# 64-wide array tiles and a two-unit-deep order for the attention units of a float32 attention and expert kernel

## The edit

The scores are made in products of 64 keys each, so that each uses a 64x64 tile of the array. The inter product multiplies 64x64 states of single heads, and its output, like that of the scores times v, lies in another order: heads 0 to 3 on partitions 0 to 63 and heads 4 to 7 on 64 to 127, over two banks; `w_in` is loaded in the matching order of rows, in two transfers. The state is made and kept for single heads, 128x256 instead of 128x512. q and k are transposed two units ahead, the copy of q moves from VectorE to ScalarE, and TensorE's order within a unit becomes transposes (n + 2), scores (n + 1), inter (n), state (n), scores times v (n). v is loaded apart from q and k, all loops over units are unrolled, and the gate weights are loaded and split within the first MLP block.

```diff
-        qdecT = take("qdecT", [P, 2, PAIRS, C])
+        qdecT = take("qdecT", [P, U * B, PAIRS, C])
         sc = take("sc", [P, 2, 2, PAIRS, C])
         kdec = take("kdec", [P, 2, H, D])
-        kv = take("kv", [P, B, PAIRS, P])
-        kvdec = take("kvdec", [P, B, PAIRS, P])
+        kv = take("kv", [P, B, PAIRS, D])
+        kvdec = take("kvdec", [P, B, PAIRS, D])
         dmask = take("dmask", [P, H, C])
         qpow = take("qpow", [P, PAIRS, C])
-        bank = [ctx.enter_context(nc.psum_tensor(f"bank{i}", [P, 512], F32)) for i in range(8)]
+        banks = ctx.enter_context(nc.psum_tensor("banks", [P, 8, 512], F32))
+        bank = [banks[:, i, :] for i in range(8)]
 
         def heads(b):
-        def diag(t, r):
-            return t[r * D:(r + 1) * D, :, r * D:(r + 1) * D]
+        def mixed():
+            return banks[:, 4:6, 0:2 * C].rearrange("p k (m c) -> p m k c", m=2)
+
+        def x_unit(n, a):
+            tokens = x[:, n // (U * B), a, :, n % (U * B) * P:(n % (U * B) + 1) * P]
+            return tokens.rearrange("p (m k) c -> p m k c", k=2)
+
+        NU = NC * B
...
+            def load_qk(n):
+                if n >= U * B:
+                    sp.wait_ge(q_tr, n - U * B + 1)
+                    sp.wait_ge(k_tr, n - U * B + 1)
+                    sp.wait_ge(kdec_ok, n - U * B + 1)
+                load(n, 0)
+                load(n, 1)
+
+            def load_v(n):
+                if n >= U * B:
+                    sp.wait_ge(state_mm, n - U * B + 1)
+                    sp.wait_ge(av_ok, n - U * B + 1)
+                load(n, 2)
...
-            load(0, 0, 0)
-            load(0, 0, 1)
-            load(0, 0, 2)
-
+            load_qk(0)
             sp.wait_ge(zrow_ok, 1)
             sp.dma_start(skew_dram.ap(), zrow[0:SK, :, :].rearrange("p h w -> p (h w)")).then_inc(skew_out, 16)
-            load(0, 1, 0)
-            load(0, 1, 1)
+            load_qk(1)
...
-            load(0, 1, 2)
-            load_unit(0, 2)
-            load_unit(0, 3)
-            sp.dma_start(wg[:, :, 0:E], w_gate.rearrange("(j p) e -> p j e", p=P),
-                         allow_slow_non_contiguous=True).then_inc(wg_in, 16)
-            sp.dma_start(wg[:, :, E:2 * E], w_ogate.rearrange("(j p) e -> p j e", p=P),
-                         allow_slow_non_contiguous=True).then_inc(wg_in, 16)
-
+            load_v(0)
+            load_qk(2)
+            load_v(1)
             sp.wait_ge(consts_ok, 1)
             sp.dma_start(rows_dram[N:N + 1, :], zero_row[0:1, :]).then_inc(init_out, 16)
-            with sp.Fori(1, NC // U) as i:
-                for sl in range(U * B):
-
-                    sp.wait_ge(state_mm, U * B * (i - 1) + sl + 1)
-                    load_unit(i, sl)
...
-                sp.dma_start(raw_in[:, kt % 2, :, :], w_in.rearrange("(j p) f -> p j f", p=P)[:, :, kt * P:(kt + 1) * P]
-                             ).then_inc(raw_in_in[kt % 2], 16)
+                for c in range(2):
+                    rows = w_in.rearrange("(c j d) f -> c d j f", c=2, d=D)[c, :, :, kt * P:(kt + 1) * P]
+                    sp.dma_start(raw_in[c * D:(c + 1) * D, kt % 2, :, :], rows).then_inc(raw_in_in[kt % 2], 16)
...
-            load_in(0)
+            for n in range(3, NU):
+                load_qk(n)
+                load_v(n - 1)
+                if n == NU - 1:
+                    load_in(0)
+            load_v(NU - 1)
             load_in(1)
             for kt in range(KT):
+                if kt == 2:
+                    sp.dma_start(wg[:, :, 0:E], w_gate.rearrange("(j p) e -> p j e", p=P),
+                                 allow_slow_non_contiguous=True).then_inc(wg_in, 16)
+                    sp.dma_start(wg[:, :, E:2 * E], w_ogate.rearrange("(j p) e -> p j e", p=P),
+                                 allow_slow_non_contiguous=True).then_inc(wg_in, 16)
                 load_out(kt)
...
+            def decay(n):
+                b, sl = n % B, n % (U * B)
+                pool.wait_ge(k_in[sl], 16 * (n // (U * B) + 1))
+                if n >= B:
+                    pool.wait_ge(state_mm, n - B + 1)
+                else:
+                    pool.wait_ge(mask_in, 16 * (P // SK))
+                    pool.wait_ge(tables_ok, 1)
+                nc.gpsimd.tensor_tensor(kdec[:, b, :, :], qkv[:, sl, 1, :].rearrange("p (h d) -> p h d", h=H),
+                                        dmask[:, :, C - 1].unsqueeze(2).broadcast_to([P, H, D]),
+                                        ALU.mult).then_inc(kdec_ok, 1)
+                if n >= B:
+                    pool.wait_ge(kv_ok, n - B + 1)
+                nc.gpsimd.tensor_tensor(kvdec[:, b, :, :], kv[:, b, :, :],
+                                        lpow_c[:, :].unsqueeze(2).broadcast_to([P, PAIRS, D]),
+                                        ALU.mult).then_inc(kvdec_ok, 1)
 
             pool.wait_ge(kv_zero, 1)
-            decay(0, True, False)
-            with pool.Fori(1, NC // U - 1) as i:
-                decay(i, False, False)
-            decay(NC // U - 1, False, True)
-
+            for n in range(NU - B):
+                decay(n)
...
+            def q_back(n):
+                act.wait_ge(q_tr, n + 1)
+                if n >= 2:
+                    act.wait_ge(qk_ok, n - 1)
+                nc.scalar.copy(qT[:, n % 2], heads(0)).then_inc(qT_ok, 1)
+
+            def k_back(n):
+                act.wait_ge(k_tr, n + 1)
+                if n >= 2:
+                    act.wait_ge(qk_ok, n - 1)
+                nc.scalar.copy(kT[:, n % 2], heads(1)).then_inc(kT_ok, 1)
+
+            def x_hi(n):
+                act.wait_ge(av_ok, n + 1)
+                nc.scalar.copy(x_unit(n, 0), mixed()).then_inc(xhi_ok, 1)
...
+                        if kt == KT - 2:
+                            act.wait_ge(wg_in, 32)
+                            nc.scalar.copy(wg_parts[:, :, 0, :], wg[:, :, :]).then_inc(wghi_ok, 1)
...
-            attend(NC // U - 1, False, True)
+            for n in range(2):
+                q_back(n)
+                k_back(n)
+            for n in range(NU):
+                if n >= 1:
+                    x_hi(n - 1)
+                if n + 2 < NU:
+                    q_back(n + 2)
+                    k_back(n + 2)
+                else:
+                    split_in(n + 2 - NU)
+            x_hi(NU - 1)
...
+            def q_decay(n):
+                dve.wait_ge(qT_ok, n + 1)
+                if n >= U * B:
+                    dve.wait_ge(inter_ok, n - U * B + 1)
+                nc.vector.tensor_tensor(qdecT[:, n % (U * B)], heads(0), qpow[:, :, :], ALU.mult).then_inc(qdec_ok, 1)
+
+            def mask_part(n):
                 dve.wait_ge(qk_ok, n + 1)
-                if free:
+                if n >= 2:
                     dve.wait_ge(av_ok, n - 1)
                 for r in range(2):
-                    last = nc.vector.tensor_tensor(sc[:, b, r], heads(2 + r),
+                    last = nc.vector.tensor_tensor(sc[:, n % 2, r], heads(2 + r),
                                                    dmask[:, :, :].rearrange("p (g r) c -> p r g c", r=2)[:, r],
                                                    ALU.mult)
                 last.then_inc(masked, 1)
...
+            def x_lo(n):
+                dve.wait_ge(xhi_ok, n + 1)
+                nc.vector.tensor_tensor(x_unit(n, 1), mixed(), x_unit(n, 0).bitcast(F32), ALU.subtract).then_inc(xlo_ok, 1)
+
+            def state_back(n):
+                b = n % B
+                dve.wait_ge(state_mm, n + 1)
+                dve.wait_ge(kvdec_ok, n + 1)
+                dve.wait_ge(inter_ok, n + 1)
+                nc.vector.tensor_tensor(kv[:, b, :, :], bank[6][:, 0:PAIRS * D].rearrange("p (g d) -> p g d", g=PAIRS),
+                                        kvdec[:, b, :, :], ALU.add).then_inc(kv_ok, 1)
...
-            attend(NC // U - 1, False, True)
+            for n in range(2):
+                q_decay(n)
+            dve.wait_ge(mask_in, 16 * (P // SK))
+            mask_part(0)
+            for n in range(NU):
+                if n >= 1:
+                    x_lo(n - 1)
+                if n + 2 < NU:
+                    q_decay(n + 2)
+                if n + 1 < NU:
+                    mask_part(n + 1)
+                if n < NU - B:
+                    state_back(n)
+                else:
+                    split_in(n + 2 - NU)
+            x_lo(NU - 1)
             mlp(0, True, False)
...
                     last = nc.tensor.transpose(bank[bk][:, g * P:(g + 1) * P], src[:, g * P:(g + 1) * P], ident[:, :])
                 last.then_inc(done, 1)
 
+            def unit_T(n):
+                sl, turn = n % (U * B), n // (U * B) + 1
+                pe.wait_ge(q_in[sl], 16 * turn)
+                if n:
+                    pe.wait_ge(qT_ok, n)
                     pe.wait_ge(qdec_ok, n)
                 transposes(0, qkv[:, sl, 0, :], q_tr)
+                pe.wait_ge(k_in[sl], 16 * turn)
+                if n:
```

(176 more changed lines are left out.)

## The program it belongs to

```python
# q, k, v: (2 batches, 8 heads, 768, 64); block = 64
for b in range(nb):
    intra = np.einsum('bhic,bhjc->bhij', qb, kb) * Dmask[None]
    intra = np.einsum('bhij,bhjd->bhid', intra, vb)
    inter = np.einsum('bhid,bhde->bhie', qb * lam_pow[None], kv_state)
    out[:, :, sl] = intra + inter
    kb_dec = kb * rev_pow[None]
    kv_state = lam_block * kv_state + np.einsum('bhsd,bhse->bhde', kb_dec, vb)
x = out as rows of 512                       # 1536 tokens
h = np.maximum(x @ w_in, 0.0)                # 512 -> 2048
x = h * h @ w_out                            # 2048 -> 512
e_idx = argmax(x @ w_gate)                   # 8 experts
y = relu(x @ w1[e]) @ w2[e], scaled by gate probability and sigmoid(x @ w_output_gate)
```

## Where the time went without the edit

| | |
|---|---|
| median of 3 runs | 573.14 us (572.42 to 575.93) |
| the profiled execution's own time | 571.83 us |
| its span | 570.1 us |
| TensorE busy (multiplies) | 548.1 us, 96% |
| VectorE, ScalarE, GpSimd busy | 265.6, 220.7, 62.0 us |
| mean granted TensorE clock | 0.989 |
| DMA in 10 to 15, 15 to 20, 20 to 30, 30 to 40 us | 215, 218, 198, 160 GB/s |
| first mask multiply on VectorE, its wait for the mask's DMA | 5.9 us |
| attention's last unit: start of its inter product | 70.00 us |

### One profiled run, no edit

How to read it: one execution, slowest core, us unless ns; L and a number is a source line. 1 busy time by engine, 2 the same in 40 slices (tenths; PEclk the granted TensorE clock), 3 DMA queues, 4 the chain that set the end, 5 groups by cost and what they waited for, 6 DMA issues and landing times.

```text
span 570.1 us, 9273 instructions
## 1 busy us (share of the span) xinstructions
PE 548.1 (96%) x2971; PEld 454.2 (80%) x2972; DVE 265.6 (47%) x417; ACT 220.7 (39%) x346; POOL 62.0 (11%) x76
## 2 busy tenths in 40 slices
PE   7899999999999999999999995899999999999994
PEld 6789888888888887888887884788888888888883
DVE  4787764444333222224453348528144537871110
ACT  1222253443332222224343336237255748862221
POOL 2544000000000000000000000311112111221100
PEclk9999999999999999999999997899999999999999
DMA  8987343333020000042212217717338466931000
GB/s 163 203 179 148 90 131 110 78 108 93 18 75 1 0 1 1 1 149 108 74 37 79 104 41 292 238 41 248 111 93 287 156 230 224 331 118 37 25 18 2
DMA packets 68240, 63.34 MB, mean 111 GB/s; under 512 B 41231, under 2 KB 50447, under 8 KB 68178
## 3 DMA queue, kind: packets, MB, share of 16 engines
q1 hardware_dynamic: 65570, 55.36, 32.9%
q0 software_dynamic: 2640, 7.61, 4.0%
HBM read 56.40 MB, written 7.60 MB: 112 GB/s over the span
## 4 chain that ended last, share of the span: by engine, by line
PE 92%; DVE 3%; DMA 2%; issue 1%; ACT 1%; SPq 0%; POOL 0%; DVEq 0%; ACTq 0%; POOLq 0%
PE bank L1020 23%; PE bank L1099 23%; PE bank L1238 16%; PE bank L1225 15%; PE bank L983 6%; PE bank L1055 2%; PE bank L1005 2%; PE bank L1064 2%; PE bank L1044 2%; PE bank L1109 1%; DMA dmask<-decay_rows 1%; DMA lam_sb<-in_lam 1%; DMA decay_rows<-zrow 0%; DVE wexp L777 0%; DVE zrow L673 0%
## 5 line engine op out<-in xcount | busy, mean ns | idle before, releaser
L1020 PE MATMUL bank<-x,win 128*128 (+1 forms) x576 | 139.1, 392 | 0.0
L1099 PE MATMUL bank<-wout,hsplit 128*128 128x512 f32 x576 | 137.4, 389 | 0.0
L1099 PEld LDWEIGHTS bank<-wout,hsplit 128*128 128x128 f32 x576 | 108.1, 188 | 22.5
L1020 PEld LDWEIGHTS bank<-x,win 128*128 128x128 f32 x576 | 107.2, 188 | 22.5 <-issue 0.2
L1238 PE MATMUL bank<-wexp,h2T 128*128 x384 | 96.0, 399 | 0.0
L1225 PE MATMUL bank<-wexp,xsT 128*128 x384 | 94.2, 394 | 0.8 <-DVE xsT L942 0.8
L1225 PEld LDWEIGHTS bank<-wexp,xsT 128*128 128x128 f32 x384 | 70.8, 188 | 15.0 <-issue 1.0
L1238 PEld LDWEIGHTS bank<-wexp,h2T 128*128 128x128 f32 x384 | 70.1, 188 | 13.3
L792 DVE TENSOR_TENSOR hsplit<-sq_h,hsplit 128x512 fp32r<-128x512 f32 x48 | 33.2, 693 | 82.3 <-ACT hsplit L552 82.1
L942 DVE TENSOR_TENSOR h2T<-bank,h2T 128x512 fp32r<-128x512 f32 x32 | 22.1, 692 | 96.9 <-ACT h2T L626 73.6
L552 ACT CAST hsplit<-sq_h 128x512 fp32r<-128x512 f32 x48 | 29.8, 621 | 87.8 <-PE bank L1099 84.0
(11 more groups left out here) (149 smaller groups left out, 439.5 us busy)
## 6 DMA issues: line engine op xcount, KB each, us to landing
raw_e<-in_moe_w SPq DMA_DIRECT2D x64, 512.0 KB, 4.9
raw_in<-in_moe_w_in SPq DMA_DIRECT2D x16, 256.0 KB, 3.2
raw_out<-in_moe_w_out SPq DMA_DIRECT2D x16, 256.0 KB, 2.8
qkv<-in_q SPq DMA_DIRECT2D x12, 256.0 KB, 3.5
qkv<-in_k SPq DMA_DIRECT2D x12, 256.0 KB, 4.4
qkv<-in_v SPq DMA_DIRECT2D x12, 256.0 KB, 4.5
x_rows<-y_sb SPq DMA_DIRECT2D x12, 256.0 KB, 2.2
dmask<-decay_rows SPq DMA_DIRECT2D x4, 128.0 KB, 3.4
```

The lines of the kernel that those rows point to most:

```text
L1020: last = nc.tensor.matmul(bank[kt % 2][:, :], win[:, kt, a, j, :], x[:, blk, c, j, :], start=(j == 0 and (a, c) == THREE[0]), stop=(j == J ...
L1099: last = nc.tensor.matmul(bank[4 + r][:, :], hsplit[:, kt % 2, a, r * P:(r + 1) * P], wout[:, kt, c, :], start=(kt == 0 and (a, c) == THRE ...
```

## Timing with the edit

Faster: a run takes 1.5% less time than it did.

The changed kernel took 564.70 us (median of 4 runs, 563.78 to 565.90) where the kernel before took 572.78 us (4 runs, 571.59 to 575.93): a ratio of 0.9846 with a 95% interval of 0.9817 to 0.9874, faster by 1.5%. The profiled execution of the changed kernel took 565.90 us with a span of 564.2 us.

The account below looks back on a forecast made before the run. TensorE was taken to set the pace in the attention units. About 0.6 us less per unit over some eleven units gave 6 us, the earlier start about 1: 573.1 - 7 = 566 us, range 560 to 575.

Parts of the forecast that it names:

- Inter, forecast 0.44 us less per unit: Attention units, inter product: half the multiplying and four 64x64 tiles side by side, from 0.99 to some 0.55 us.
- State, forecast 0.14 us less: Attention units, state product: 64 columns streamed but sixteen weight loads at 53 ns each, from 1.09 to about 0.95 us.
- Scores, forecast unchanged: Attention units, scores: same arithmetic, four 64x64 tiles with half-wide weights instead of two 64-row tiles, 1.09 us again.
- The order, forecast to start 1 us sooner: Attention start: transposing two units ahead fills the decay mask wait, v and gate weights no longer precede it, about 1 us.
- The danger named, too many small instructions: Scores' 32 loads and multiplies: at 64 ns a pair, units 0.9 us longer, kernel 582 us; slower by over 1%: 0.14.
- DMA, forecast to need 175 GB/s: Attention loads: 0.79 MB per 4.5 us, 175 GB/s, less than the 198 to 218 that early slices reached.

## Afterwards

### Why the prediction was right, and which of its terms were not

**The main cause.** The kernel became 8.1 us faster (572.78 to 564.70 us) because TensorE, which has no idle time between attention units, needs 3.985 us for a unit instead of 5.12. The 64-wide inter and state products do it. With state alone made 128 wide again a unit took 4.61 us and the kernel 570.98 us; with inter alone undone 4.64 us and 571.59 us; with all products undone and the new order, the loads and the q copy kept, 5.12 us and 576.97 us, no gain at all. The forecast of 566 us (560 to 575) rested on this cause and on its place, and held. That it came within 1.3 us is in part luck: three of its terms were wrong, and they partly cancelled.

**Inter, forecast 0.44 us less per unit.** The group went from 0.99 to 0.55 us from start to start. The reasoning was half the arithmetic, since the zero half of the block-diagonal state is gone, and four tiles side by side. Right in size. Its sixteen pairs of load and multiply now come 34 ns apart, where pairs with the same 128 columns in 128x64 tiles come 61 to 64 ns apart (scores times v); that fits tiles that work side by side, which no row shows directly.

**State, forecast 0.14 us less: mis-sized by a factor of three to four.** The group went from 1.09 to 0.52 us. The forecast took 53 ns between two 128x64 weight loads, seen beside scores times v, as the price of a load. But beside multiplies of 64 instead of 128 streamed columns the same loads come 34 ns apart (4.4 us for 128), so the 53 ns was no floor of the load; it was the pace of the multiplies beside it. Undoing the state group alone cost 6.3 us, where the forecast's reading gave about 1.5.

**Scores, forecast unchanged: right for the arithmetic, wrong for the unit.** The group fell from 1.09 to 0.92 us. The three single undoings add 0.62, 0.22 and 0.65 us to a unit, 1.49 in sum, but all together they add only 1.14. The excess of 0.36 us has a pattern. Each group of products uses one tile shape of the array (64x64, 64x128, 128x64 or 128x128). The changed kernel changes this shape three times per unit; the kernel before does so four times, and so does each kernel with one group undone. Each single undoing therefore pays for one more change, three in sum, and the whole only for one: 0.36 us over two is 0.18 us for a change of shape. The new products in the old order, with four changes and no idle time of the multiplies, took 4.145 us a unit, 0.16 more than 3.985, which is nearly the same price.

The traces show this price in two more ways. Groups whose own instructions are the same take longer when a neighbour has another shape: the 64x64 scores 0.92 us ahead of the 64x64 inter and 1.04 ahead of a 128x128 one; the 128x128 inter 0.99 us with one neighbour of its shape and 1.09 with none; the 128x128 state 0.99 and 1.09. And on the weight load side, in the steady part of the kernel before, of the changed kernel and of the five kernels with products or order undone, a gap of 0.07 to 0.17 us stands ahead of every change of shape and ahead of no group that follows one of its own shape. The Trainium skill, in "TensorEngine Tiling (Array Packing)", section Key Properties, says that changing the tiling mode drains TensorE; the runs agree that such a change costs time, 0.16 to 0.18 us here, though no row names a drain. By this price inter is worth 0.47 us of the 1.14, state 0.44, the scores' narrower products 0.04, and one change of shape fewer 0.18: the scores pay because they make inter's neighbour the same shape. This split is worked out; no run isolated a change of shape with everything else fixed.

**The order, forecast to start 1 us sooner: wrong in sign.** The argument was that v and the gate weights no longer travel ahead of the decay mask and that transposes would fill the wait for it. The mask's transfers were issued at 9.28 us, before at 9.27: they wait for the table and its way through DRAM, not for v, and the gate weights had been issued behind them even before (19.01 us). The transposes of unit 1 could not fill the wait either. They start at 10.53 us in both kernels, when their q lands. The kernel before did the scores of unit 0 while it waited; the changed kernel has them behind the transposes and stands idle for 3.50 us, and q of unit 2, needed early, costs 1.65 us more, with DMA at 218 to 224 GB/s from 15 to 21 us. Besides, TensorE worked at half pace from 10.5 until 20.8 us, while before it was at full pace at 16.2. Net of the work moved ahead this start cost 2.6 us, and with the old products the kernel with all the rest of the change was 4.2 us slower than the kernel before. Not all of the 2.6 us is the order's: with the new products in the old order TensorE was at half pace as well, at 15.66 us and until about 20 us (granted clock 0.50 from 13 to 19 us). Set against that kernel, the new order costs 1.8 us up to unit 1's scores times v (25.88 against 21.59 us, less 2.46 of transposes, scores and state moved ahead). So the errors cancelled in part: some 11 us gained in the units, 2.6 us lost at the start, where 6 and a gain of 1 had been forecast.

**The danger named, too many small instructions.** It did not come. The forecast held 34 ns a pair of load and multiply to be needed, had read 31 ns from products of 20 columns, and feared 64 ns. The 32 pairs of a scores group took 0.92 us from start to start, 29 ns a pair; the products of 20 columns, by the same measure, 27 ns (0.98 us for 36 in the kernel before). So the reading that it would just fit was right.

**DMA, forecast to need 175 GB/s.** At the shorter unit it moved 203 GB/s from 22 to 58 us, and TensorE waited for no load in that stretch. The MLP was as before: its end came 8.19 us earlier, the attention's end 8.16.

**Left open.** Putting unit 0's scores ahead of unit 1's transposes again gave 563.44 us, with runs that overlap those of the changed kernel (564.70); the trace shows 0.8 us. Full pace came at about 20 instead of 20.8 us, and with the new products in the old order throughout at about 20 us too, so what let the kernel before recover by 16.2 us was not found. What in TensorE the price of a change of shape pays for is open too.

### What to carry to other kernels

Where one engine's groups stand back to back, a new order has no waits to fill. Here it paid only through which group stood beside which, and it cost at the start, where loads had not landed. Put TensorE groups of the same tile shape side by side, and count the changes of shape per turn of the loop. Block-diagonal packing that fills a 128-wide array with zeros, or computes halves that are thrown away, is worth replacing by 64x64 or 128x64 tiles; here that about halved two groups in float32 (0.99 to 0.55 and 1.09 to 0.52 us). A rate read from weight loads that overlap multiplies is a bound by the slower of the two, so before using it as a load's price, find a place where the multiplies are short.

### What was not expected of the hardware

- A change of tile shape between back-to-back groups cost about 0.16 to 0.18 us of TensorE's time. The multiply side shows no idle time for it; the weight load side does, 0.07 to 0.17 us ahead of each change.
- The granted clock's record can miss a slow stretch. In the kernel with only the scores undone it reads 1.00 (of 2.4 GHz) from 17 to 21 us, while its second scores group, at 18.90, took 2.08 us and the same group later 1.16. The Trainium skill, in "TensorE: Matmul & The Clock Gate", Part 1, warns that the trace's clock events have been seen to be unreliable on trn2; this case agrees. The kernel before is a second instance: its record reads 1.00 from 8 to 14 us, while its first scores group took 2.08 us. The duration of a known group is the better witness. The window from 19 to 21 us of the kernel with only the scores undone (PE, PEld, DVE, ACT, POOL busy; clock; DMA share; GB/s) and the two groups:

```profile
19.00:21.00 2.00, 2.00 (x20) 1.78 (x24) 0.10 (x1) 0.59 (x1) 0.00 (x0) 1.00 1.35 218
```

```profile
18.90 2.08 PE L1003 MATMUL banks<-qT,kT 64*128 64x128 f32 x16
...
24.16 1.16 PE L1003 MATMUL banks<-qT,kT 64*128 64x128 f32 x16
```
